# Attention heads turned on VectorE instead of TensorE, written-out loops and a rearranged first tile, in a kernel of chunked attention and two feed-forward layers

### Which function is being tuned?

```python
for c in range(nc):                      # chunks of 32 queries
    # keys: 8 memory keys + 16 to the left + 32 own + 8 to the right = 64
    scores = scale * np.matmul(q_c, k_full.transpose(0, 1, 3, 2))
    scores = scores - np.max(scores, axis=-1, keepdims=True)
    a = np.exp(scores)
    a = a / (np.sum(a, axis=-1, keepdims=True) + 1e-09)
    out[:, :, c_start:c_end] = np.matmul(a, v_full)
x = out.transpose(0, 2, 1, 3).reshape(B * S, H * D)
h = x @ w_in;  x = np.maximum(0.01 * h, h) @ w_out
h = x @ w_in2; P = a0 + a1*h + a2*h**2 + a3*h**3
Q = 1.0 + abs(b0) * abs(h) + abs(b1) * h**2
out = (P / (Q + 1e-6)) @ w_out2
```

### What was edited?

Four things change. The heads are no longer turned by TensorE. VectorE transposes blocks of 32 by 32 (`turn_heads`, in place of TensorE's function of that name), and so that such blocks are enough, the places of heads and chunks in the scores, values and weights are rearranged; the rows of `w_in` are permuted on the host to match. VectorE turns in the same step in which it normalises, and ScalarE and VectorE save the heads in the step after (`SAVE_AT`, the same steps as `TURN_AT`).

The loops of TensorE, ScalarE and VectorE are written out; those of SyncE stay.

In the first tile each of the three groups has a place of its own (`spare` for the third), and all three groups' queries and keys are issued first, then the values, then the weight halves. The subtraction of the maximum goes: ScalarE gets the negated, scaled maximum as a bias and sums the row as it goes (`first_exp`), for which it takes 8 instructions of 64 columns for a group in place of one of 512. The first `gemm1` does its 8 matmuls with the high part of x before it waits for the low part. `keep_warm` has other counts.

The weight halves of the first layer are loaded and split in the order in which TensorE asks for them (`W_ORDER`).

```diff
+W_ORDER = [(f - LAG * half, half) for f in range(NF + LAG) for half in (0, 1) if 0 <= f - LAG * half < NF]
+W_PLACE = {s: j for j, s in enumerate(W_ORDER)}
...
-    FIRST_F = 14
+    FIRST_F = 12
...
+    def half_of(st, j):
+        return (j + st) % 2
+
+    def q_of(b, st, j, c):
+        at = (2 * st + j // 2) * P + c * CHUNK
+        r0 = DH * half_of(st, j)
+        return grp[b][r0:r0 + DH, at:at + CHUNK]
...
-                 Att(4, first[:, 1024:1536], leaky_flat[:, 0:512], stats[:, 2, :, :])]
+                 Att(ATT, first[:, 1024:1536], leaky_flat[:, 0:512], stats[:, 2, :, :])]
...
             load_qk(0, 0)
             load_qk(1, 1)
-            load_v(0, 0)
+            load_qk(2, 2)
             sp.dma_start(ident[:, :], ident_in).then_inc(ident_loaded, 16)
-            load_raw(0, 0, first=True)
-            load_v(1, 1)
-            load_qk(2, 2)
-            for j in range(1, RAW):
+            for c in range(3):
+                load_v(c, c)
+            for j in range(RAW):
                 load_raw(j, j, first=True)
             sp.dma_start(cf[:, 0:6], coef).then_inc(coef_loaded, 16)
-            load_raw(4, 0)
-            load_raw(5, 1)
-            load_v(2, 2)
-            load_raw(6, 2)
-            load_raw(7, 3)
             load_group(3, 3)
+            for j in range(RAW, 2 * RAW):
+                load_raw(j, j - RAW)
...
             def scores(c, at):
 
-                for pair in range(PAIRS):
-                    for par in range(2):
-                        for ch in range(CPG):
+                for cc in range(CPG):
+                    col = (cc % 2) * 2 + cc // 2
+                    for st in range(SETS):
+                        for j in range(SLOTS):
                             last = nc.tensor.matmul(
-                                psum[CHUNK * ch:CHUNK * (ch + 1), at.bank + par, KEYS * pair:KEYS * (pair + 1)],
-                                q_of(c % 2, pair, par, ch), k_of(c % 2, pair, par, ch), start=True, stop=True)
+                                psum[CHUNK * j:CHUNK * (j + 1), at.bank + st, KEYS * col:KEYS * (col + 1)],
+                                q_of(ring(c), st, j, cc), k_of(ring(c), st, j, cc), start=True, stop=True)
                 last.then_inc(scores_ready, 1)
...
-            def turn_heads(g, at):
-
-                pe.wait_ge(normalised, g + 1)
-                for pair in range(PAIRS):
-                    last = nc.tensor.transpose(psum[:, at.bank, P * pair:P * (pair + 1)],
-                                               at.probs[:, P * pair:P * (pair + 1)], ident[:, :])
-                last.then_inc(turned, 1)
...
+            def first_gemm1():
+
+                wait_weights(0, 0, False)
+                bank = psum[:, H_BANKS[0], 0:TILE]
+                pe.wait_ge(xh_ready, GPT)
+                for k in range(KT):
+                    for w in (w_hi, w_lo):
+                        nc.tensor.matmul(bank, w[:, 0, 0, P * k:P * (k + 1)], x_hi[:, 0, k, :],
+                                         start=(k == 0 and w is w_hi), stop=False)
+                pe.wait_ge(x_ready, GPT)
+                for k in range(KT):
+                    last = nc.tensor.matmul(bank, w_hi[:, 0, 0, P * k:P * (k + 1)], x_lo[:, 0, k, :],
+                                            start=False, stop=(k == KT - 1))
+                last.then_inc(h_ready, 1)
...
-            with pe.Fori(0, TILES // 2 - 1) as i:
+            for i in range(0, TILES // 2 - 1):
                 tile_a(i, 0, False)
                 tile_a(i, 1, False)
...
+            def first_exp(g, at):
+
+                act.wait_ge(shifted, g + 1)
+                for st in range(SETS):
+                    for c in range(CPG):
+                        n = CPG * st + c
+                        last = nc.scalar.activation(at.probs_s[:, st, c, :], at.scores[:, st, c, :], ACT.Exp,
+                                                    scale=SCALE, bias=at.safe[:, n:n + 1],
+                                                    accum_out=at.sums_v[:, n // 2, n % 2:n % 2 + 1])
+                last.then_inc(exp_ready, 1)
...
+            def first_maxima(g, gi, at):
+
+                dve.wait_ge(scores_ready, g + 1)
...
+                nc.vector.tensor_reduce(at.max_v, at.scores, AX.X, ALU.max).then_inc(maxima_ready, 1)
+                dve.wait_ge(maxima_ready, g + 1)
+                nc.vector.tensor_scalar(at.safe, at.st[:, 0, :], -SCALE, None, ALU.mult).then_inc(shifted, 1)
...
+            def turn_heads(g, at):
+
+                dve.wait_ge(normalised, g + 1)
+                nc.vector.transpose(at.heads_t, at.probs).then_inc(turned, 1)
...
                         if f in VALUES_AT:
                             normalise(g0 + VALUES_AT[f], loop_att[VALUES_AT[f]])
-                        if f in TURN_AT:
-                            save_heads_low(g0 + TURN_AT[f], TURN_AT[f], (tp + 1) % 2, loop_att[TURN_AT[f]])
+                            turn_heads(g0 + VALUES_AT[f], loop_att[VALUES_AT[f]])
+                        if f in SAVE_AT:
+                            save_heads_low(g0 + SAVE_AT[f], SAVE_AT[f], (tp + 1) % 2, loop_att[SAVE_AT[f]])
```

More of the change, by code:

```diff
@@ L39 @@
 P = 128
-PAIRS = HEADS // 2
+SETS, SLOTS = 2, 4
 CPG = P // CHUNK
+DHALVES = DH // CHUNK
 TILE = 384
@@ L428, in transpose_probs @@
                 pe.wait_ge(exp_ready, g + 1)
-                for pair in range(PAIRS):
-                    last = nc.tensor.transpose(psum[:, at.bank, P * pair:P * (pair + 1)],
-                                               at.probs[:, P * pair:P * (pair + 1)], ident[:, :])
+                for a in range(2 * SETS):
+                    last = nc.tensor.transpose(psum[:, at.bank, P * a:P * (a + 1)],
+                                               at.probs[:, P * a:P * (a + 1)], ident[:, :])
@@ L432, in transpose_probs @@
                 last.then_inc(transposed, 1)
             def wait_values(g, c):
[L435 removed]
+                pe.wait_ge(v_loaded[ring(c)], loads(g, c))
                 pe.wait_ge(probs_t_ready, g + 1)
             def values(c, at):
[L440 to L447 removed]
@@ L448, in values @@
-                last.then_inc(heads_ready, 1)
-            def turn_heads(g, at):
-                pe.wait_ge(normalised, g + 1)
-                for pair in range(PAIRS):
-                    last = nc.tensor.transpose(psum[:, at.bank, P * pair:P * (pair + 1)],
-                                               at.probs[:, P * pair:P * (pair + 1)], ident[:, :])
-                last.then_inc(turned, 1)
+                for st in range(SETS):
+                    for cp in range(2):
+                        for c2 in range(2):
+                            for j in range(SLOTS):
+                                q0 = (st * 2 + cp) * P + j * CHUNK
+                                last = nc.tensor.matmul(
+                                    at.values_at[CHUNK * j:CHUNK * (j + 1), c2, st, :, cp, :],
+                                    at.probs_t[DH * c2:DH * (c2 + 1), q0:q0 + CHUNK],
+                                    v_of(ring(c), st, j, cp, c2), start=True, stop=True)
@@ L605, in _ @@
             tile_b(0, 1, False)
-            with pe.Fori(1, TILES // 2 - 1) as i:
+            for i in range(1, TILES // 2 - 1):
                 tile_b(i, 0, False)
@@ L724, in _ @@
                 step_a(f, f)
-            with act.Fori(0, TILES // 2 - 1) as i:
+            for i in range(0, TILES // 2 - 1):
                 tile_a(i, 0, False)
@@ L732, in _ @@
             tile_b(0, 1, False)
-            with act.Fori(1, TILES // 2 - 1) as i:
+            for i in range(1, TILES // 2 - 1):
                 tile_b(i, 0, False)
@@ L893, in _ @@
                 step_a(f, f)
-            with dve.Fori(0, TILES // 2 - 1) as i:
+            for i in range(0, TILES // 2 - 1):
                 tile_a(i, 0, False)
@@ L905, in _ @@
             tile_b(0, 1, False)
-            with dve.Fori(1, TILES // 2 - 1) as i:
+            for i in range(1, TILES // 2 - 1):
                 tile_b(i, 0, False)
@@ L937, in slices @@
         return np.stack([a, w_out.reshape(NF, P, D_MODEL)], axis=1).reshape(HALVES, P, D_MODEL)
-    weights = np.concatenate([slices(inputs["moe_w_in"], inputs["moe_w_out"]),
+    w_in = inputs["moe_w_in"].reshape(SETS, SLOTS, DHALVES, CHUNK, D_FF).transpose(0, 2, 1, 3, 4).reshape(D_MODEL, D_FF)
+    first_layer = slices(w_in, inputs["moe_w_out"])[[2 * f + half for f, half in W_ORDER]]
+    weights = np.concatenate([first_layer,
                               slices(inputs["moe2_w_in"], inputs["moe2_w_out"])])
```

206 lines of the change are left out of this document (112 added, 94 removed).

### What did one profiled run look like?

How to read it: one execution, slowest core, us unless ns; L and a number is a source line. 1 busy time by engine, 2 the same in 40 slices (tenths; PEclk the granted TensorE clock), 3 DMA queues, 4 the chain that set the end, 5 groups by cost and what they waited for, 6 DMA issues and landing times.

```text
span 1163.3 us, 23737 instructions
## 1 busy us (share of the span) xinstructions
PE 1152.6 (99%) x9077; PEld 1080.8 (93%) x9077; DVE 715.2 (61%) x1363; ACT 562.5 (48%) x1154; POOL 125.5 (11%) x132
## 2 busy tenths in 40 slices
PE   8999999999999999999999999999999999999998
PEld 7999999999999999999999999999999899999996
DVE  4544334434344344343326888888887888888887
ACT  2323223332232232322226676676767767676765
POOL 5871120211202111100000000000000000000000
PEclk9999999999999999999999999999999999999999
DMA  8552434325525354320586001020201002020000
GB/s 290 203 179 84 149 128 155 129 79 175 173 85 171 100 181 116 130 66 2 216 306 236 39 12 71 1 82 1 82 1 44 40 0 81 0 81 1 28 1 28
DMA packets 43017, 114.76 MB, mean 99 GB/s; under 512 B 4897, under 2 KB 5025, under 8 KB 42913
## 3 DMA queue, kind: packets, MB, share of 16 engines
q1 hardware_dynamic: 42912, 113.33, 28.4%
HBM read 77.66 MB, written 35.65 MB: 97 GB/s over the span
## 4 chain that ended last, share of the span: by engine, by line
PE 97%; DMA 1%; DVE 1%; issue 1%; POOL 0%; ACT 0%; SPq 0%; DVEq 0%; ACTq 0%
PE psum L480 15%; PE psum L482 15%; PE psum L481 15%; PE psum L495 8%; PE psum L496 8%; PE psum L497 8%; PE psum L514 7%; PE psum L515 7%; PE psum L513 7%; PE psum L444 1%; PE psum L422 1%; PE psum L454 1%; PE psum L430 1%; PE psum L461 1%; DMA raw<-weights_in 1%
## 5 line engine op out<-in xcount | busy, mean ns | idle before, releaser
L480 PE MATMUL psum<-x_hi,w_hi 128*128 128x384 f32 x1024 | 343.7, 336 | 1.4 <-issue 1.4
L482 PE MATMUL psum<-x_hi,w_lo 128*128 128x384 f32 x1024 | 344.0, 336 | 0.0
L481 PE MATMUL psum<-x_lo,w_hi 128*128 128x384 f32 x1024 | 343.0, 335 | 0.0
L787 DVE TENSOR_TENSOR scratch<-psum,scratch 128x384 f32<-128x384 f32 x128 | 71.4, 558 | 273.2 <-ACT scratch L633 272.4
L633 ACT ACTIVATE scratch<-psum 128x384 f32<-128x384 f32 x128 | 62.8, 491 | 289.7 <-PE psum L482 288.4
L480 PEld LDWEIGHTS psum<-x_hi,w_hi 128*128 128x128 f32 x1024 | 192.3, 188 | 7.9 <-issue 2.0
L481 PEld LDWEIGHTS psum<-x_lo,w_hi 128*128 128x128 f32 x1024 | 192.2, 188 | 5.4
L482 PEld LDWEIGHTS psum<-x_hi,w_lo 128*128 128x128 f32 x1024 | 192.1, 188 | 0.0
L495 PE MATMUL psum<-g_hi,w_hi 128*128 128x384 f32 x512 | 179.4, 350 | 0.0
L496 PE MATMUL psum<-g_lo,w_hi 128*128 128x384 f32 x512 | 171.7, 335 | 0.0
L497 PE MATMUL psum<-g_hi,w_lo 128*128 128x384 f32 x512 | 171.6, 335 | 0.0
(11 more groups left out here) (61 smaller groups left out, 1405.3 us busy)
## 6 DMA issues: line engine op xcount, KB each, us to landing
scratch<-groups_in SPq DMA_DIRECT2D x24, 768.0 KB, 5.1
raw<-weights_in SPq DMA_DIRECT2D x64, 256.0 KB, 4.1
scratch<-groups_in SPq DMA_DIRECT2D x24, 512.0 KB, 4.4
w_hi_scratch<-w_high SPq DMA_DIRECT2D x32, 256.0 KB, 4.1
w_lo_scratch<-raw SPq DMA_DIRECT2D x32, 256.0 KB, 4.4
w_hi<-w_hi_scratch SPq DMA_DIRECT2D x32, 256.0 KB, 3.6
w_lo<-w_lo_scratch SPq DMA_DIRECT2D x32, 256.0 KB, 4.3
x_hi_scratch<-x_hi SPq DMA_DIRECT2D x8, 768.0 KB, 3.4
```

Source lines behind the costliest of these rows:

```text
L480: nc.tensor.matmul(bank, hi, x_hi[:, b, k, :], start=(k == 0), stop=False)
L481: nc.tensor.matmul(bank, hi, x_lo[:, b, k, :], start=False, stop=False)
L482: last = nc.tensor.matmul(bank, lo, x_hi[:, b, k, :], start=False, stop=(k == KT - 1))
```

### What were the times without the change?

| | |
|---|---|
| median of 3 runs | 1166.28 us (1166.07 to 1166.97) |
| the profiled execution's own time | 1165.09 us |
| its span in the trace | 1163.3 us |
| TensorE busy | 1152.6 us, 99% of the span |
| VectorE busy | 715.2 us, 61% |
| ScalarE busy | 562.5 us, 48% |
| GpSimd busy | 125.5 us, 11% |
| DMA | 114.76 MB, mean 99 GB/s |

### What happened to the run time?

Faster: a run takes 0.92% less time than it did.

The changed kernel took 1155.99 us, the median of 4 runs (1155.16 to 1156.85). The kernel before took 1166.62 us in the same job (4 runs, 1166.07 to 1169.84). The ratio is 0.9908, 95% interval 0.9895 to 0.9920. So the change won 10.6 us where 15.1 were forecast, and the time lies 1 us above the range. The direction was right; the size was not.

A forecast was written before the change was run, and what follows sets the result against it. TensorE was taken as the bound, busy 99% of the span and holding 97% of the chain. Turned heads 9.8, loops 2.85 and first tile 2.5 sum to 15.1 us off 1166.28: 1151.2 us, range 1147.2 to 1155.

The forecast's parts named there:

- Turned heads leave TensorE: Phase A: 21 group turns off TensorE at 0.47 us each, 9.8 us less.
- the cover that was named: Phase A: VectorE's transpose of 0.68 to 1.4 us fits in its waits for ScalarE, averaging 2.2 us a step.
- Saves in the step behind the turn: Phase A: ScalarE and VectorE save heads in the same step as before, so next scores see no later input; no cost.
- Loops: Loop turns in phases A and B: writing out closes three TensorE gaps, 2.85 us less, bounds 0 and 2.85.
- The rival that straight code must also be fetched in pieces that TensorE cannot wait out: Loop turns: the 2.85 us of gaps stay, giving 1154.1 us; chance 0.07.
- The first tile: Ahead of the first step: first `gemm1` begins at 22.3 us instead of 24.76, 2.5 us earlier; bounds 0.6 and 4.9.
- Weights stay ahead by 3.5 us or more: First steps: GpSimd's split weight halves are ready at least that long before TensorE asks for them.
- Small exponentials: First tile, ScalarE: 24 exponentials taken at 0.33 us each, bounds 0.23 and 0.41.
- The rival of dear exponentials: First tile: exponentials at 0.43 us each, so the start gains nothing; 1153.6 us, chance 0.15 including a cold TensorE.
- a cold TensorE: First step: its first 15 matmuls at 0.34 instead of 0.175 us, cancelling the start's gain; 1153.6 us, shared chance 0.15.
- Scores in one bank: Scores of each group: neighbouring row halves write one PSUM bank; stream costed at nothing extra, 0.1 us either way a group.
- The slower rival: Scores: row halves cannot share a bank, doubling each 0.79 us stream, 19 us more, giving 1170 us; chance 0.04.

The follow-up runs named there:

- e4_psum_turn: Changed kernel with VectorE's transpose in the later tiles writing the turned heads back to their group's PSUM bank, first tile left in SBUF; 1154.75 us.
- e7_early: Changed kernel with eight warming matmuls instead of two between the transposes of groups 0 and 1; 1156.52 us.
- e9_order: Changed kernel with SyncE's load order and waits of the kernel before in the first tile; 1157.16 us.
- e11_pause_old_softmax: e10_early_pause with the first tile's softmax of the kernel before; 1151.98 us.
- e3_unrolled: Kernel before with only its six loops of TensorE, ScalarE and VectorE written out; 1163.51 us against 1166.4.
- e2_loops: Changed kernel with the six loops of TensorE, ScalarE and VectorE put back; 1170.94 us, ratio 1.0030 to the kernel before.
- e1_hold: Changed kernel with one more SyncE wait, holding the weight loads behind the three values' loads until two groups are transposed; 1154.26 us.
- e6_old_softmax: e1_hold with the first tile's softmax of the kernel before; 1154.61 us.
- e10_early_pause: e8_all with SyncE waiting for the first scores ahead of the first values' load, and two warming matmuls again; 1150.60 us.
- e8_all: Changed kernel with turned heads in PSUM in all tiles, third group's values and later weight halves held back, and eight warming matmuls; 1150.46 us.

### Why was the prediction wrong, point by point?

**Turned heads leave TensorE, 9.8 us.** Right, with the cover that was named: the instruction lasts 0.71 us and no step is longer for it.

**Saves in the step behind the turn, costed at nothing.** Wrong. The text reasoned that no scores see a later input, and did not ask what the low part reads. One of its two operands moved from PSUM to SBUF, and beside GpSimd it lasts up to 1.1 us longer. `e4_psum_turn` shows the cause: the gaps of 0.3 and 1.0 us are closed there and the span is 1.6 us shorter. The gap of 0.8 at 39.5 us stays there. That it comes from `g_lo` beside GpSimd fits all thirteen traces but is not shown by a run; that it comes from the late start does not fit, since `e7_early` and `e9_order` start as late without it and `e11_pause_old_softmax` has one at 36.9 with its first product at 23.6.

**Loops, 2.85 us.** Right, and shown alone in the kernel before (`e3_unrolled`, 2.9); in the changed kernel the loops would cost some 15 (`e2_loops`). The rival that straight code must also be fetched in pieces that TensorE cannot wait out was given 0.07 and rejected because the written-out tiles ran without a gap. For those tiles that holds. Ahead of the first step it does not: the mechanism was real, at another place.

**The first tile, 2.5 us.** This is the step that failed: it was to win 2.5 us and lost 1.3. The sum of durations from row to row took DMA as a supplier of data only, and the chain had no term for TensorE's own instructions. All three values' and four weights' loads, asked for at once, kept the queues at 400 GB/s until 16 us, and a packet of 16 KiB that TensorE needed went at 17.02. The stop was 3.89 us; `e1_hold` shows that some 2 us of it are the data, and that 1.8 remain when they are away. The low clock behind the stop adds to it: the eight warming matmuls take 1.05 us more. "Weights stay ahead by 3.5 us or more" held: GpSimd waited 1.56 us for a half at 24.5 us, since the loads behind group 3's values waited for TensorE's late values, but every half of the first layer was split at least 8.3 us before TensorE asked for it. The Trainium skill (Runtime: NRT & Kernel Launch, Instruction fetch mechanics) says that crossing a 16 KiB boundary is mostly hidden. Behind the start the traces of the written-out kernels agree (TensorE has no wait of "issue" after 24 us); at the start they do not.

**Small exponentials, 0.33 us each.** Mis-sized on the safe side: 0.29. TensorE waited 1.17 us for those of the second group, which ended at 12.3 us and not at 14.05; what was won there went into the stop behind it. The rival of dear exponentials was false. Its second half, a cold TensorE, came about, but ahead of the first step: that step's matmuls follow each other at 0.17 us.

**Scores in one bank.** The slower rival was false. From a group's first score to its first transposed probabilities it is 5.06 us in both kernels (median of 21 groups), and the stream takes 0.79 although neighbours of different row halves now write one bank.

With one cause mended and the other in part, the order of loads and the PSUM copy bring the kernel to 1150.5 us. That this is near the 1151.2 forecast bears nothing out: it is another kernel, and its chain at the start is another one, though the first product stands at 22.7 us against the 22.3 forecast.

### What carries over to other kernels?

Loads that are issued at once ahead of a start, because "they come anyway", compete with the instructions that an engine has still to fetch: look for "issue" in the first chain, and hold back what is not needed yet. When an intermediate moves from PSUM to SBUF, look up every instruction that reads it beside another SBUF operand, and whether GpSimd works at that time, for either of the two can be drawn out. A gain of written-out loops, measured in one kernel, is no figure for the next.

### What was not expected of the hardware?

At the start a fetch of 16 KiB takes 0.96 to 1.59 us, and TensorE goes on 1.1 to 1.5 us after it. With the DMA queues almost empty it still left stops of 1.4 to 1.8 us at the start (`e6_old_softmax`, `e10_early_pause`, `e1_hold`). A loop's turn cost up to 3.04 us on TensorE in one program and at most 1.00 in another. In the steps `x_lo` from two SBUF operands took 0.69 us alone and 1.05 to 1.77 when GpSimd had begun before it; when VectorE had begun first it took 0.69, and GpSimd's instruction up to 1.16 instead of 0.62. From PSUM and SBUF it took 0.68 or 0.69 in all cases. The granted clock was 0.50 for 6 us after a stop of 3.89 us in one execution of the changed kernel and 0.72 in another, stayed at 1.00 up to 25 us after the 1.79 us of `e1_hold`, and was at 0.50 from 15 to 18 us after the 1.96 us of `e8_all`. So the length of the stop alone does not tell what the clock does.
